# Maxima across partitions by a product with the identity and a DVE maximum, in attention and the feed-forward network

**Profile.** The page is one execution under the profiler, slowest core; times in us unless marked ns, Lnnn a source line. Parts: engine busy times, 40 slices in busy tenths (PEclk is TensorE's granted clock), DMA queues, the critical chain, the costliest instruction groups (busy, mean ns, idle before and its releaser), DMA issues. The chain is left out here.

```text
span 1661.5 us, 26823 instructions
## 1 busy us (share of the span) xinstructions
PE 1462.7 (88%) x8267; PEld 786.5 (47%) x8268; DVE 810.4 (49%) x1409; ACT 584.3 (35%) x867; POOL 234.9 (14%) x346
## 2 busy tenths in 40 slices
PE   5574776638998989999995999999999999999998
PEld 4464665514444445455542444444444444444443
DVE  4574766767757776633323333333333333434323
ACT  2343443325534444533332323232323232323222
POOL 4345551211111112111110000000000000000000
PEclk9877887859999999999997999999999999999999
DMA  9445454253413333111111000000000000000000
GB/s 290 103 137 150 153 153 146 77 197 131 150 38 140 138 142 142 44 51 39 50 45 57 26 26 26 26 25 25 25 25 25 25 25 19 32 2 24 0 26 26
DMA packets 55562, 123.90 MB, mean 75 GB/s; under 512 B 4432, under 2 KB 20816, under 8 KB 53200
## 3 DMA queue, kind: packets, MB, share of 16 engines
q1 hardware_dynamic: 45904, 91.55, 16.8%
q0 software_dynamic: 9600, 31.63, 5.4%
HBM read 91.35 MB, written 31.81 MB: 74 GB/s over the span
## 5 line engine op out<-in xcount | busy, mean ns | idle before, releaser
L1581 PE MATMUL ps_o<-wo,act 128*128 128x512 f16 x1728 | 396.5, 379 | 0.9 <-DVE act L1710 0.9
L1568 PE MATMUL ps_hf<-yT,wi 128*128 (+1 forms) x1728 | 397.0, 379 | 0.0
L1705 DVE SCALAR_TENSOR_TENSOR act_f<-ps_hf,unit,sig 128x512 f32<-128x512 f32 x144 | 108.1, 751 | 377.9 <-ACT sig L1629 377.3
L1581 PEld LDWEIGHTS ps_o<-wo,act 128*128 128x128 f16 x1728 | 168.9, 98 | 205.3 <-DVE act L1710 1.9
L1568 PEld LDWEIGHTS ps_hf<-yT,wi 128*128 128x128 f16 x1728 | 167.9, 98 | 196.6 <-issue 0.6
L1285 PE MATMUL ps_he<-w,xT_e 128*128 x960 | 222.8, 390 | 25.1 <-ACT xT_e L1360 15.2
L1629 ACT ACTIVATE sig<-ps_hf,h_scale 128x512 f32<-128x512 f32 x144 | 99.0, 688 | 383.1 <-PE ps_hf L1568 383.1
L1314 PE MATMUL ps_ye<-w,hT_e 128*128 x960 | 213.7, 379 | 1.3 <-ACT hT_e L1332 1.3
L1285 PEld LDWEIGHTS ps_he<-w,xT_e 128*128 128x128 f16 x960 | 94.8, 100 | 148.1 <-issue 45.4
L1710 DVE TENSOR_TENSOR act<-act_f,act 128x512 f16<-128x512 f32 x144 | 99.7, 692 | 106.8 <-ACT act L1640 106.8
L1314 PEld LDWEIGHTS ps_ye<-w,hT_e 128*128 128x128 f16 x960 | 92.2, 98 | 105.7 <-issue 1.8
(11 more groups left out here) (212 smaller groups left out, 1311.4 us busy)
## 6 DMA issues: line engine op xcount, KB each, us to landing
raw<-in_moe_w SPq DMA_DIRECT2D x16, 2048.0 KB, 7.8
x_sb<-x_sorted POOLq DMA_DIRECT2D x44, 258.0 KB, 2.9
raw<-in_k SPq DMA_DIRECT2D x12, 768.0 KB, 8.1
raw<-in_v SPq DMA_DIRECT2D x12, 768.0 KB, 10.6
y_in<-y_rows SPq DMA_DIRECT2D x9, 1024.0 KB, 4.9
out<-o_sb SPq DMA_DIRECT2D x9, 1024.0 KB, 3.8
w<-in_q SPq DMA_DIRECT2D x8, 640.0 KB, 8.9
w<-in_q SPq DMA_DIRECT2D x8, 512.0 KB, 8.7
```

Source lines behind the costliest of these rows:

```text
L1568: mm = m.matmul(ps_h[:, f % 2, :], t.wi16[:, wh, c, f * P:(f + 1) * P], yT[:, par, (2 * c + yh) * GROUP:(2 * c + yh + 1) * GROUP] if isins ...
L1581: mm = m.matmul(ps_o[:, j, :], act16[ah][f % 2][:, j * P:(j + 1) * P], t.wo16[:, wh, f, :], start=(f == 0 and ah + wh == 0), stop=(f == FC ...
L1705: v.scalar_tensor_tensor(act_f[f % 2][:], ps_h[:, f % 2, :], unit[:, b:b + 1], sig[f % 2][:], ALU.mult, ALU.mult).then_inc(act_done, 1)
```

**Timings so far.**

| | us |
|---|---|
| median of 3 runs | 1661.99 (1661.84 to 1662.75) |
| the profiled execution's own time | 1663.27 |
| its span | 1661.5 |

**Reference program.**

```python
def _attn_ref(q, k, v):                       # 8 batches, 8 heads, 576 positions, 64 wide
    k_p = k.reshape(B, H, Sp, pool, D).mean(axis=3)
    v_p = v.reshape(B, H, Sp, pool, D).mean(axis=3)
    scores = scale * np.matmul(q, k_p.transpose(0, 1, 3, 2))
    scores = scores - np.max(scores, axis=-1, keepdims=True)
    attn = np.exp(scores)
    attn = attn / (np.sum(attn, axis=-1, keepdims=True) + 1e-09)
    return np.matmul(attn, v_p)
def _moe_ref(x, w_gate, w_output_gate, w1, w2):   # 4608 x 512, 8 experts, 1024 wide
    ...
    for e in range(E):
        mask = e_idx == e
        h = np.maximum(x[mask] @ w1[e], 0.0)
        out[mask] = gate_w[mask, None] * eom[mask, e, None] * (h @ w2[e])
def _moe2_ref(x, w_in, w_out):                # 512 -> 2048 -> 512
    h = x @ w_in
    g = h * (1.0 / (1.0 + np.exp(-h)))
    return g @ w_out
```

**Modification.** In attention and the feed-forward network the maximum over partitions no longer goes through POOL. PE multiplies the column of 128 maxima, read as 128 equal columns, with the identity, which lays the column out along the free axis in every partition of PSUM (in `ps_q` or `ps_t`, which the transposes use too), and DVE takes the maximum of the 128 elements. PE waits for DVE's maximum before the product and DVE waits for the product. The work on a piece moves within its four tiles: the scale comes at the end of its tile and the high and low parts behind it, the low parts 0 and 1 one tile later, and the load of piece 3 is issued one transfer earlier. In the experts, the low halves of the first expert's second matrix come after the first two token tiles' scaling; the experts' own all-reduces stay.

```diff
--- before.py
+++ after.py
@@ -332,6 +332,7 @@
     pad_out = sem("pad_out")
     wio_in = sem("wio_in")
     wmax_done = sem("wmax_done")
+    wtop_ps = sem("wtop_ps")
     wtop_done = sem("wtop_done")
     wscale_done = sem("wscale_done")
     whigh_done = sem("whigh_done")
@@ -447,8 +448,8 @@
             elif r == 1:
                 load_q(2, 0)
                 load_chunk(2, "k", 2)
+                load_block(3)
                 load_chunk(2, "v", 2)
-                load_block(3)
                 load_q(2, 1)
                 load_block(4)
             elif r == 2:
@@ -575,53 +576,36 @@
                                      out_offset=bass.IndirectOffsetOnAxis(ap=pos_i[:, r, j0 + j:j0 + j + 1], axis=0),
                                      in_=xrow[r % 2][:, j0 + j, :], in_offset=None).then_inc(x_out[r % 2], 16)
 
-        def largest(b):
-            wait(pool, wscale_done, b)
-            pool.wait_ge(wmax_done, b + 1)
-            g.partition_all_reduce(wtop[:], wmax[:], P, bass.bass_isa.ReduceOp.max).then_inc(wtop_done, 1)
-
         pool_values(0, 0)
         pool_values(0, 1)
         pool_keys(0, 2)
         more_consts()
-        largest(0)
         pool_values(0, 2)
         pool_keys(1, 0)
         pool_keys(1, 1)
-        largest(1)
         pool_values(1, 0)
         pool_values(1, 1)
 
         pool_keys(1, 2)
-        largest(2)
         pool_values(1, 2)
         pool_keys(2, 0)
         pool_keys(2, 1)
         scatter(0, range(TILES))
-        largest(3)
         pool_values(2, 0)
         pool_values(2, 1)
 
         pool_keys(2, 2)
-        largest(4)
         pool_values(2, 2)
         pool_keys(3, 0)
         pool_keys(3, 1)
-        scatter(1, range(MIX))
-        largest(5)
-        scatter(1, range(MIX, TILES))
+        scatter(1, range(TILES))
         pool_values(3, 0)
         pool_values(3, 1)
         pool_keys(3, 2)
         pool_values(3, 2)
-        largest(6)
-
-        scatter(2, range(3))
-        largest(7)
-        scatter(2, range(3, TILES))
+
+        scatter(2, range(TILES))
         scatter(3, range(ROUTES[3][2]))
-        pool.wait_ge(t.wmax_done, 2)
-        g.partition_all_reduce(t.wtop[:], t.wmax[:], P, bass.bass_isa.ReduceOp.max).then_inc(t.wtop_done, 1)
         scatter(4, range(ROUTES[4][2]))
 
     @block.tensor
@@ -678,6 +662,8 @@
         def queries_T(n):
             pe.wait_ge(qrow_ready, n + 1)
             wait(pe, qT_ready, n)
+            if n % 4 == 1 and 4 < n < 36:
+                pe.wait_ge(wtop_done, n // 4)
             for c in range(HP):
                 mm = m.transpose(ps_q[:, c * P:(c + 1) * P], qrow[:, c * P:(c + 1) * P], t.ident[:])
             mm.then_inc(qT_ps, 1)
@@ -741,6 +727,19 @@
             for k in range(TABLES):
                 mm = m.transpose(ps_q[0:1, k * TC:(k + 1) * TC], cols[0:TC, k:k + 1], t.ident[0:TC, 0:TC])
             mm.then_inc(cols_ps, 1)
+
+        def spread_max(b):
+
+            pe.wait_ge(wmax_done, b + 1)
+            pe.wait_ge(qT_ready, 4 * b + 5)
+            m.matmul(ps_q[:, 0:P], wmax[:].broadcast_to([P, P]), t.ident[:], start=True, stop=True).then_inc(wtop_ps, 1)
+
+        def spread_expert_max():
+
+            pe.wait_ge(t.wmax_done, 2)
+            for k in range(2):
+                mm = m.matmul(ps_q[:, k * P:(k + 1) * P], t.wmax[:, k:k + 1].broadcast_to([P, P]), t.ident[:], start=True, stop=True)
+            mm.then_inc(wtop_ps, 1)
 
         pe.wait_ge(ident_made, 1)
         keys_T(0, 0)
@@ -776,8 +775,12 @@
                 places(r - 1)
             if n == NTL - 1:
                 places(PAIRS - 1)
+            if n % 4 == 3 and n < 32:
+                spread_max(n // 4)
             if 1 <= n <= NTL:
                 probs_T(n - 1)
+            if n == NTL:
+                spread_expert_max()
         places(PAIRS)
         turn_tables()
 
@@ -861,17 +864,16 @@
                 exponentials(n)
             if n + 2 < NTL:
                 gather_q(n + 2)
+            if n % 4 == 0 and 4 <= n <= 32:
+                high(n // 4 - 1, 2)
+                high(n // 4 - 1, 3)
+            if n >= 1:
+                copy_pT(n - 1)
+            if n < NTL and j == 2 and r >= 1:
+                gate_exponentials(r - 1)
             if n % 4 == 3 and n < 32:
                 high(n // 4, 0)
                 high(n // 4, 1)
-            if n % 4 == 0 and 4 <= n <= 32:
-                high(n // 4 - 1, 3)
-            if n >= 1:
-                copy_pT(n - 1)
-            if n % 4 == 3 and n < 32:
-                high(n // 4, 2)
-            if n < NTL and j == 2 and r >= 1:
-                gate_exponentials(r - 1)
             if n == NTL - 1:
                 gate_exponentials(PAIRS - 1)
         act.wait_ge(x_out[0], 16 * TILES * (PAIRS // 2))
@@ -993,12 +995,16 @@
                             apply_absolute_value=True).then_inc(half_done, 1)
             if h == 1:
                 dve.wait_ge(half_done, 2 * (b + 1))
-                wait(dve, wtop_done, b)
+                wait(dve, wtop_ps, b)
                 v.tensor_reduce(wmax[:], half_max[:], AX.X, ALU.max).then_inc(wmax_done, 1)
+
+        def block_top(b):
+            dve.wait_ge(wtop_ps, b + 1)
+            wait(dve, whigh_done, 4 * b)
+            v.tensor_reduce(wtop[:], ps_q[:, 0:P], AX.X, ALU.max).then_inc(wtop_done, 1)
 
         def block_split(b):
             dve.wait_ge(wtop_done, b + 1)
-            wait(dve, whigh_done, 4 * b)
             scale_from_max(link, v, wtop[:], wbits[:], wscale[:], winv[:])
             link(v.tensor_copy(t.s_io[:, b % 2, b // 2:b // 2 + 1], wscale[:]))
             link(v.tensor_copy(t.inv_io[:, b % 2, b // 2:b // 2 + 1], winv[:]))
@@ -1081,16 +1087,17 @@
             live = 0 <= b < 2 * PAIRS
             if live and step == 0:
                 block_half_max(b, 0)
-            if live and step == 1:
-                block_split(b)
             if live and step == 2:
-                block_low(b, 2)
+                block_low(b, 0)
+                block_low(b, 1)
             if 29 <= n < 33:
                 expert_max(0, n - 29)
             if 32 <= n < 36:
                 expert_max(1, n - 32)
             if n >= 2:
                 rows_out(n - 2)
+            if live and step == 1:
+                block_top(b)
             if n < NTL and j == 4:
                 gates_in_place(r, 2)
             if r + 1 < PAIRS and j in (7, 8):
@@ -1109,11 +1116,13 @@
             if live and step == 0:
                 block_half_max(b, 1)
             if live and step == 1:
-                block_low(b, 0)
-                block_low(b, 1)
+                block_split(b)
             if live and step == 2:
+                block_low(b, 2)
                 block_low(b, 3)
             if n == NTL:
+                dve.wait_ge(wtop_ps, 2 * PAIRS + 1)
+                v.tensor_reduce(t.wtop[:], ps_q[:, 0:2 * P].rearrange("p (k s) -> p k s", k=2), AX.X, ALU.max).then_inc(t.wtop_done, 1)
                 weight_scales(t, dve, v, 0)
         choose(PAIRS)
         send_to(PAIRS)
@@ -1426,9 +1435,10 @@
                 dve.wait_ge(xhigh_done, m + 3)
                 v.scalar_tensor_tensor(x16[:, 1, :], x_sb[u][:, 0:DM], xscale[:, 0:1], x16[:, 0, :],
                                        ALU.mult, ALU.subtract).then_inc(xlow_done, 1)
+            if isinstance(m, int) and m == -1:
+                low_halves(t, dve, v, 0, 0, 1)
 
         low_halves(t, dve, v, 0, 0, 0)
-        low_halves(t, dve, v, 0, 0, 1)
         rounds(dve, step)
 
 
@@ -1470,7 +1480,7 @@
 
     y_in = sem("f_y_in")
     ymax_done = sem("f_ymax_done")
-    ytop_done = sem("f_ytop_done")
+    ytop_ps = sem("f_ytop_ps")
     yscale_done = sem("f_yscale_done")
     yhigh_done = sem("f_yhigh_done")
     ylow_done = sem("f_ylow_done")
@@ -1526,21 +1536,15 @@
         store(NG - 1)
         sp.wait_ge(o_out, 16 * NG)
 
-    @block.gpsimd
-    def _(pool):
-        p = nc.gpsimd
-
-        def step(g):
-            wait(pool, yscale_done, g)
-            pool.wait_ge(ymax_done, g + 1)
-            pool.sem_inc(passed, 1)
-            p.partition_all_reduce(ytop[:], ymax[:], P, bass.bass_isa.ReduceOp.max).then_inc(ytop_done, 1)
-
-        groups(pool, step)
-
     @block.tensor
     def _(pe):
         m = nc.tensor
+
+        def spread(g):
+
+            pe.wait_ge(ymax_done, g + 1)
+            wait(pe, yT_ready, KC * g)
+            m.matmul(ps_t[:, 0, 0:2 * P].bitcast(F32), ymax[:].broadcast_to([P, P]), t.ident[:], start=True, stop=True).then_inc(ytop_ps, 1)
 
         def turn(g, k):
 
@@ -1593,9 +1597,12 @@
                     output(g, f - 1)
                 elif not (isinstance(g, int) and g == 0):
                     output(g - 1, FC2 - 1)
+                if f == 2 and not last:
+                    spread(g + 1)
                 if f in (7, 9, 11, 13) and not last:
                     turn(g + 1, (f - 7) // 2)
 
+        spread(0)
         for k in range(KC):
             turn(0, k)
```

(7 more changed lines are left out.)

**Predicted.** Attention was taken as a lockstep of DVE and PE that POOL breaks: 72 + 4 - 2 - 22 = 52 us gained there, 4 us behind it, 3 us given back, hence 1609 us, range 1588 to 1634 us.

**After the run.** The edit saved 4.0% of the run time.

The changed kernel takes 1596.39 us (median; 1594.56 to 1597.24), against 1662.37 us for the kernel before in the same runs: a ratio of 0.9596 (95% interval 0.9577 to 0.9615), 66 us faster. The profiled execution has a span of 1595.2 us, against 1661.5 us.

What follows compares the result with a forecast made beforehand.

Steps and rivals of the forecast that it cites:

- POOL's idle around the all-reduces, and the wait for their result: Attention: PE's 44.2 us wait for POOL's value products and DVE's 27.8 us for maxima; at most 72 us goes away.
- The 4.4 us for the maxima of the experts: DVE's wait for the all-reduce ahead of the expert scales: its removal frees 4.4 us of DVE.
- new waits for the loads of the weight pieces: Attention: tiles become shorter than a piece load, so DMA waits of almost 3 us per piece, some 22 us.
- DVE's busy share would end at 77%, perhaps 85%: Attention, 45 to 330 us: DVE's share rises from 63%; at 77% the 285 us become 240, a gain of 45.
- The alternative: Attention, 45 to 330 us: with DVE busy at 85%, the gain would be 67 us.
- the two low halves behind the first token tiles: Experts, after attention: two of four low halves move behind DVE's first look at the token tile, priced at 4 us.
- the feed-forward network would lose 3 us: Feed-forward network, where PE is the chain: eight added products of about 0.4 us cost 3 us.
- the mutual waiting of PE and DVE: PE and DVE lose 2.5 us at each of 17 exchanges, plus gain lost to loads: about 1680 us; slower: 0.03.

**Why the prediction was right.**

The change was forecast to take about 53 us off and took 66 us off, in the range of 1588 to 1634 us. The main cause of the outcome is POOL: in the kernel before it did nothing for 6.5 to 10.9 us ahead of most `partition_all_reduce` instructions in attention and for about 7 us behind them, and this held up the value products that PE needs and the maxima that DVE needs. With the attention maxima put back on POOL and the rest left as changed, the kernel took 1665.42 us, a ratio of 1.0005 to the kernel before. With eight all-reduces added to the changed kernel, whose result nobody reads, it took 1639.39 us and attention 44 us more. With eight in a row attention took only about 5 us more, so what costs is POOL's change between kinds of instruction. With nothing but the method of the attention maxima changed in the kernel before, it took 1602.66 us, a ratio of 0.9641.

- **That POOL's idle around the all-reduces, and the wait for their result, were worth up to 72 us, 44 for PE waiting for POOL and 28 for DVE waiting for the maxima.** Right, and the split about right too: idle all-reduces brought back 44.0 us of attention, and waiting for them brought another 23.3 us. Both waits were on the path, not quite at full size: DVE's wait for PE, through which PE's 44.2 us reach it, fell by 37.3 us. The 4.4 us for the maxima of the experts came as well (4.2 us).
- **That 22 us would come back as new waits for the loads of the weight pieces.** This is the step that was mis-sized. DVE waits 9.4 us for these loads, where it waited 7.4 us before: 2 us, not 22. The prediction took the load to be longer than a tile without having read it; the loads landed 6.0 us after their issue (median of both matrices), and a tile of the tighter loop takes 6.6 us (30 tiles from 42.6 to 239.9 us). What was feared happened to one of the loads in the loop: it landed after 11.4 us, and DVE waited 5.8 us for it; in the kernel before it had waited 5.3 us for the same piece. With 2 us in place of 22 the sum would have been 1589 us, at the very edge of the range and 7 us too fast; the 6.9 us by which DVE's wait for PE fell short of the 44.2 us are of that size. So the middle of the range was missed by 13 us because one term was 20 us too large, and part of that error was hidden by another.
- **That DVE's busy share would end at 77%, perhaps 85%.** It rose to 86% over the bulk of attention. The 77% came from a stretch of 40 us that still held a wait of 4.4 us for an all-reduce, so it was no measure of the undisturbed pace. The alternative stood beside it: 67 us at 85%. Attention gained 67.2 us, and DVE was busy 84% from 45 us to its end. That the two agree to the us is luck, since the 85% was not read from any row.
- **That the two low halves behind the first token tiles were worth 4 us.** The first expert product came 4.0 us earlier against the low half. With them put back, and the network's maxima on POOL, the experts took 532.4 us instead of 530.1 us: 2.3 us kept, the rest given back within the experts. Seven traces put the difference at about 3 us, with a scatter as large as that.
- **That the feed-forward network would lose 3 us to the products on PE, its chain.** It took 784.1 us instead of 781.1 us with POOL's maxima. The size is right, the reckoning only in part: it had eight products of 0.4 us. There are nine, each of two records of 0.28 us in the trace, and 0.8 us of the 3.0 us lie at the start of the network, where PE's first transposes begin 11.8 us after the load instead of 11.0 us. In this part POOL has no other work and does not change between kinds of instruction, and the all-reduce was cheap: DVE waited 0.6 us for it in all. Here the change is a small loss.
- **That the mutual waiting of PE and DVE could cost more than the gain.** The prediction gave about 1680 us for this, with 2.5 us lost at each of 17 exchanges; that is 42.5 us, and it comes to about 1680 us only on top of the slow end of the range. It did not happen: in one exchange of the trace of the changed kernel, at 71 us, DVE takes the maximum 3.2 us after it handed over the column, with its tile work in between and no wait, and PE waits 3.4 us in five waits for DVE's maximum. In the old order of the piece work, with the method alone, DVE waited 5.5 us in all for PE's product. The new order was worth 1 to 3.4 us in attention, and the times of the whole allow up to 9 us.

The Trainium skill, "GPSIMD Engine Reference", section 2.1 (Instruction dispatch), says that the first call of a freshly loaded POOL kernel costs a load of code of about 6 us that no instruction in the profile shows. The traces agree in kind, and nearly in size: around eight all-reduces in a row POOL is idle 6.62 us before the first and 7.23 us before the next ordinary instruction, with no releaser, and not between them. That it is a load of code was not shown here; that it comes with the change between an all-reduce and ordinary work, in both directions and more than once in a run, was.

What stays open: how much of the 23.3 us is DVE waiting for the result and how much is POOL, which does nothing while it waits for DVE's column. No run tells these apart. Nor does any run say how much of the gain came by PE's clock, whose mean over the bulk of attention rose from 0.81 to 0.90 while its pauses became fewer.

**What to carry to other kernels.**

Look at what stands around a short POOL instruction, not at its own 0.38 us: idle times of about 7 us put to "issue" on both sides were here a price for changing the kind of instruction, paid twice each time an all-reduce stood alone among POOL's ordinary work. An experiment with the instructions in a row tells this from a price of the instruction itself. Where POOL also feeds the path, take the maximum over partitions on PE and DVE, or bunch the all-reduces; where POOL has nothing else to do, leave it there. Before pricing a give-back, read the duration that it rests on. The trace of the kernel before gives no landing time for the loads that were feared, but its timeline has their issues and the DVE maxima that waited for them, 5.6, 5.7 and 8.4 us apart.

**What the runs showed of the hardware.**

- POOL stood idle 6.62 us ahead of a `partition_all_reduce` that followed other work, and 7.23 us ahead of the ordinary tensor operation behind it. Eight all-reduces in a row, each waited for, took 3.48 us, 0.44 us each. Elsewhere in the kernel before the idle ahead was 6.5 to 10.9 us where no wait for DVE's column lay in it, and the idle behind 6.8 to 7.4 us.
- This time can pass while POOL waits for its input: in the kernel before, DVE finished a column at 112.14 us after POOL had been idle for 16 us, and the all-reduce began at 112.36 us.
- An indirect DMA issue on POOL did not bring this idle time: in the kernel before an all-reduce at 218.70 us was followed by an indirect DMA at 219.27 us with 0.20 us of idle, and the idle came only at the next ordinary operation (7.33 us). In the changed kernel an ordinary operation follows nine such issues without idle.
- A float32 product of 128 by 128 with the identity stands in the trace as two records of 0.28 us (median), 0.55 us in all, and DVE's maximum over its result in PSUM takes 0.28 us. Nine such exchanges made the feed-forward network 3.0 us longer.
- PE's mean granted clock in the bulk of attention, a mixture of its two levels of 1.2 and 2.4 GHz, was 0.81 where PE was busy 65% of the time (45 to 290 us before) and 0.90 where it was busy 84% (45 to 240 us after). The mean of the 480 products of attention's output fell from 382 to 354 ns, 9.9 us of PE's busy time.
